# First feed-forward blocks issued ahead of a step's outputs, and weight splits moved from TensorE to ScalarE and DMA

**Trace summary.** How to read it: one execution, slowest core, us unless ns; L and a number is a source line. 1 busy time by engine, 2 the same in 40 slices (tenths; PEclk the granted TensorE clock), 3 DMA queues, 4 the chain that set the end, 5 groups by cost and what they waited for, 6 DMA issues and landing times.

```text
span 934.3 us, 14107 instructions
## 1 busy us (share of the span) xinstructions
PE 912.2 (98%) x5132; PEld 742.9 (80%) x5132; DVE 867.0 (93%) x1017; ACT 672.7 (72%) x849; POOL 143.9 (15%) x129
## 2 busy tenths in 40 slices
PE   8979899999999999999999999999999999999997
PEld 7757788877888778787888878888888888888886
DVE  6789899999999999999889999999999999999996
ACT  4599988887888888778898997565565555655553
POOL 0033322222222222222223221000000000000000
PEclk9998999999999999999999999999999999999999
DMA  8767632223222422310213385010010010000000
GB/s 272 214 135 187 128 87 65 61 59 89 55 57 57 119 66 68 90 46 18 85 48 140 107 197 99 4 68 1 1 67 1 1 68 1 34 0 1 35 1 34
DMA packets 42484, 66.97 MB, mean 72 GB/s; under 512 B 4784, under 2 KB 26288, under 8 KB 42416
## 3 DMA queue, kind: packets, MB, share of 16 engines
q1 hardware_dynamic: 38672, 56.97, 20.9%
q0 software_dynamic: 3168, 8.65, 5.6%
q10 hardware_dynamic: 576, 0.46, 0.2%
HBM read 47.19 MB, written 9.44 MB: 61 GB/s over the span
## 4 chain that ended last, share of the span: by engine, by line
PE 76%; DVE 11%; ACT 6%; issue 5%; POOL 1%; DMA 0%; DVEq 0%; ACTq 0%; POOLq 0%
PE PS L439 12%; PE PS L441 11%; PE PS L440 11%; PE PS L459 11%; PE PS L460 11%; PE PS L461 11%; PE PS L355 2%; DVE T L850 2%; DVE T L860 2%; PE PS L383 2%; PE PS L397 2%; DVE GL L865 1%; ACT T L577 1%; PE PS L336 1%; DVE T L842 1%
## 5 line engine op out<-in xcount | busy, mean ns | idle before, releaser
L439 PE MATMUL PS<-X,WH 128*128 128x512 f32 x576 | 229.4, 398 | 8.3 <-DMA WL<-w 4.4
L441 PE MATMUL PS<-X,WL 128*128 128x512 f32 x576 | 225.3, 391 | 0.0
L440 PE MATMUL PS<-X,WH 128*128 128x512 f32 x576 | 225.2, 391 | 0.0
L459 PE MATMUL PS<-GH,WH 128*128 128x512 f32 x570 | 222.4, 390 | 1.1 <-DVE GL L865 0.5
L460 PE MATMUL PS<-GL,WH 128*128 128x512 f32 x570 | 222.0, 389 | 0.0
L461 PE MATMUL PS<-GH,WL 128*128 128x512 f32 x570 | 221.8, 389 | 0.0
L607 ACT ACTIVATE GH<-T 128x1024 fp32r<-128x1024 f32 x96 | 101.5, 1057 | 131.3 <-DVE T L860 131.0
L208 POOL TENSOR_TENSOR T<-T 128x512 f32<-128x512 f32 x96 | 123.6, 1291 | 391.2 <-DVE T L850 127.2
L439 PEld LDWEIGHTS PS<-X,WH 128*128 128x128 f32 x576 | 108.5, 188 | 34.9 <-issue 5.9
L441 PEld LDWEIGHTS PS<-X,WL 128*128 128x128 f32 x576 | 108.5, 188 | 23.1
L459 PEld LDWEIGHTS PS<-GH,WH 128*128 128x128 f32 x570 | 107.1, 188 | 24.8 <-DVE GL L865 1.4
(11 more groups left out here) (85 smaller groups left out, 1037.8 us busy)
## 6 DMA issues: line engine op xcount, KB each, us to landing
LD<-akq SPq DMA_DIRECT2D x20, 448.0 KB, 4.1
RAW<-w SPq DMA_DIRECT2D x22, 384.0 KB, 5.0
WL<-w POOLq DMA_DIRECT2D x22, 384.0 KB, 5.9
X<-XA SPq DMA_DIRECT2D x42, 144.0 KB, 2.7
x<-XO SPq DMA_DIRECT2D x6, 768.0 KB, 4.4
QK<-x SPq DMA_DIRECT2D x6, 768.0 KB, 4.3
LD<-akq SPq DMA_DIRECT2D x20, 224.0 KB, 4.3
V<-v SPq DMA_DIRECT2D x21, 192.0 KB, 4.3
```

The costliest lines, as they stand in the source:

```text
L439: e.matmul(h, WH[:, f, wk], XH[:, b, k, :], start=k == 0, stop=False)
L440: e.matmul(h, WH[:, f, wk], XL[:, b, k, :], start=False, stop=False)
L441: last = e.matmul(h, WL[:, f, wk], XH[:, b, k, :], start=False, stop=k == KT - 1)
L459: e.matmul(bank[j], WH[:, f, wj], GH[:, b, :], start=start, stop=False)
```

**Timings so far.**

| | before |
|---|---|
| time, median of 3 runs | 936.12 us (935.39 to 936.39) |
| profiled execution | 936.02 us |
| its span | 934.3 us |
| granted TensorE clock, mean | 0.996 |
| TensorE busy | 912.2 us (98%) |
| VectorE busy | 867.0 us (93%) |
| ScalarE busy | 672.7 us (72%) |
| GpSimd busy | 143.9 us (15%) |
| `block_in` matmuls, three lines | 229.4, 225.2, 225.3 us busy |
| `block_out` matmuls, three lines | 222.4, 222.0, 221.8 us busy |
| chain that ended last | PE 76%, DVE 11%, ACT 6%, issue 5% |

**Computes.**

```python
# attention: batch 4, heads 8, 768 positions, head dim 48
state = np.zeros((B, H, D, D))
for t in range(S):
    state = alpha[:, :, t, :, None] * state + np.einsum('bhd,bhe->bhde', k[:, :, t], v[:, :, t])
    y[:, :, t] = np.einsum('bhd,bhde->bhe', q[:, :, t], state)
x = y.transpose(0, 2, 1, 3).reshape(3072, 384)
# first feed-forward: 384 -> 2048 -> 384
h = x @ w_in
P = a[0] + a[1] * h + a[2] * h**2 + a[3] * h**3
Q = 1.0 + abs(b[0]) * abs(h) + abs(b[1]) * h**2
x = (P / (Q + 1e-06)) @ w_out
# second feed-forward, same sizes, weights w_in2, w_out2
h = x @ w_in2
return (h * tanh(log(1 + exp(h)))) @ w_out2      # h > 20 uses h for the logarithm
```

**Change tried.** TensorE no longer splits weights. The first seven chunks are split by ScalarE and the adding DMA during the first steps, and the later ones are assigned to other blocks. The weight loads and the writes of `X` are reordered in SyncE's queue. The extra matmuls of `keep_warm` go from 26, 5 and 4 to 5, 6 and then 4, 3, 3 and 10 behind the four steps, and 4 before the first block. VectorE scans one step ahead instead of two. Blocks 0 and 1 come before the new state and the output of the fifth step, and blocks 2 and 3 use accumulator banks 0 and 1 for their hidden values. The first output comes after the sixth block instead of the seventh.

```diff
@@ -33,9 +33,9 @@
 AHEAD = 2 * COUPLES
 RATIONAL_EPS = 1e-6
 FREE = BLOCKS - FB
-BY_PE = 5
+AT_ONCE = 7
 LATER = {4: (9, 10, 11), 5: (12, 13, 14, 15)}
-SPLITS1 = {1: (5,), 3: (6, 7), 5: (8,), 7: (9, 10), 9: (11, 12), 11: (13, 14), 13: (15,)}
+SPLITS1 = {2: (7,), 3: (8,), 5: (9,), 7: (10, 11), 9: (12,), 11: (13, 14), 13: (15,)}
 SPLITS2 = {86: (0,), 88: (1,), 90: (2,), 92: (3,), 94: (4, 5), 96: (6, 7), 98: (8, 9), 100: (10, 11), 102: (12, 13),
            104: (14, 15)}
 BY_DVE = (0, 1, 2, 3, 4)
...
@@ -141,16 +140,14 @@
 
         def by_engine(m, f):
 
-            return f in BY_DVE if m else f < BY_PE
+            return m and f in BY_DVE
 
         def h_bank(n):
+            if n in (2, 3):
+                return bank[n - 2]
             if n < FREE:
                 return bank[3 + n % 2]
             return bank[3 + (n - FREE) % 5] if n < BLOCKS else bank[4 + n % 4]
...
@@ -187,9 +184,11 @@
             e.memset(CA[:, 5:6], 2.0).then_inc(S["consts"], 1)
 
             def add_raw(m, f):
-                e.wait_ge(S["w_neg"], FB - BY_PE + BY_DMA.index(f) + 1 if m else f - BY_PE + 1)
+                e.wait_ge(S["w_neg"], FB + BY_DMA.index(f) + 1 if m else f + 1)
                 e.dma_start(WL[:, f, :], w[m, f], accum_op=ALU.add).then_inc(s_wl[f], 16)
 
+            for f in range(AT_ONCE):
+                add_raw(0, f)
             for n in range(BLOCKS):
                 t1, t2, _, _ = work(n, 1)
                 e.wait_ge(S["h_k"], n + 1)
@@ -206,7 +205,7 @@
                 else:
                     e.wait_ge(S["g_made"], n // 2)
                 e.tensor_tensor(t2, t2, t1, ALU.mult).then_inc(S["q_made"], 1)
-                for f in SPLITS1.get({0: n + 1, 3: n}.get(n % SPT), ()):
+                for f in SPLITS1.get({0: n + 1, 2: n if n == 2 else None, 3: n}.get(n % SPT), ()):
                     add_raw(0, f)
                 for f in SPLITS2.get(n - 1, ()):
                     if f in BY_DMA:
@@ -271,17 +270,17 @@
             load_w(0, 3)
             e.dma_start(CF[:, :], coef.to_broadcast([P, 6])).then_inc(S["coef"], 16)
             load_v(4)
-            lay_x(0)
             load_w(0, 4)
+            load_w(0, 5)
             load_alpha(5)
             load_kq(5)
+            lay_x(0)
+            load_w(0, 6)
             lay_x(1)
-            load_w(0, 5)
+            load_w(0, 7)
             lay_x(2)
             lay_x(3)
             load_alpha(6)
-            load_w(0, 6)
-            load_w(0, 7)
             load_v(5)
             load_w(0, 8)
             for c in range(SPT, STEPS):
@@ -398,37 +397,25 @@
                                      SM[:, i, j, :], start=not carries(c) and j == 0, stop=j == PAIRS - 1)
                 m.then_inc(S["y_made"], 1)
 
...
             def block_in(n):
                 m, i, f = n // BLOCKS, n // FB, n % FB
                 b, h = i % 2, h_bank(n)
                 if m == 0:
-                    if f < BY_PE:
-                        e.wait_ge(S["w1_low"], max(f + 1, 4))
-                    else:
-                        e.wait_ge(s_wl[f], 16)
+                    e.wait_ge(s_wl[f], 16)
                     e.wait_ge(S["x_laid"], 96 * (i + 1) * SPT)
                     if n >= FREE + 5:
                         e.wait_ge(S["p_made"], n - 4)
                     elif n >= FREE + 2:
                         e.wait_ge(S["x_low"], STEPS)
-                    elif n >= 2:
+                    elif n >= 6:
                         e.wait_ge(S["p_made"], n - 1)
+                    elif n >= 4:
+                        e.wait_ge(S["p_made"], n - 3)
                 else:
                     if f in BY_DVE:
                         e.wait_ge(S["w_low"], BY_DVE.index(f) + 1)
                     else:
-                        e.wait_ge(s_wl[f], 16 if f < BY_PE else 32)
+                        e.wait_ge(s_wl[f], 32)
                     e.wait_ge(S["x2_low"], i - TILES + 1)
                     if n >= BLOCKS + 4:
                         e.wait_ge(S["w_made"], BLOCKS + (n - 4 - BLOCKS) // 2 + 1)
@@ -449,7 +436,7 @@
                     e.wait_ge(S["x2_out"], TILES)
                     e.wait_ge(S["p_made"], BLOCKS)
                 elif n == 0:
-                    e.wait_ge(S["w1_low"], BY_PE)
+                    e.wait_ge(S["p_made"], 4)
                 elif f == 0 and m == 0:
                     e.wait_ge(S["x2_out"], i)
                 elif f == 0 and m:
@@ -463,23 +450,34 @@
 
             e.wait_ge(S["ident"], 1)
             e.wait_ge(S["ones"], 1)
-            keep_warm(26)
+            keep_warm(5)
             for j in range(PAIRS):
                 e.matmul(Y4[:, j, :], IDENT[:, :], ONES[:, :], start=True, stop=True)
             transpose_k(0)
-            keep_warm(5)
+            keep_warm(6)
             for c in range(SPT + 1):
                 scores(c)
                 y_begin(c)
-                if c < SPT:
+                if c == SPT - 1:
+                    y_end(c)
+                    new_state(c)
+                elif c < SPT:
                     new_state(c)
                     y_end(c)
+                if c < SPT:
                     transpose_k(c + 1)
-                if c == 0:
-                    keep_warm(4)
-                for f in ((), (0,), (1,), (2, 3), ())[c]:
-                    split_w(f)
-            for n in range(0, BLOCKS, SPT):
+                    keep_warm((4, 3, 3, 10)[c])
+            keep_warm(4)
+            block_in(0)
+            block_in(1)
+            new_state(SPT)
+            y_end(SPT)
+            transpose_k(SPT + 1)
+            block_in(2)
+            scores(SPT + 1)
+            block_in(3)
+            y_begin(SPT + 1)
+            for n in range(SPT, BLOCKS, SPT):
                 c = SPT + n // SPT
                 if c < STEPS:
                     new_state(c)
@@ -487,21 +485,20 @@
                 if c + 1 < STEPS:
                     transpose_k(c + 1)
                 block_in(n)
-                if n == 0:
-                    split_w(4)
                 if n >= 6:
                     block_out(n - 6)
                 block_in(n + 1)
-                if n >= 5:
+                if n == SPT:
+                    block_out(0)
+                else:
                     block_out(n - 5)
                 if c + 1 < STEPS:
                     scores(c + 1)
                 block_in(n + 2)
-                if n >= 4:
+                if n > SPT:
                     block_out(n - 4)
                 block_in(n + 3)
-                if n >= 3:
-                    block_out(n - 3)
+                block_out(n - 3)
                 if c + 1 < STEPS:
                     y_begin(c + 1)
             for n in range(BLOCKS, BLOCKS + 6):
...
@@ -629,64 +622,75 @@
                              ACT.Copy, scale=-1.0).then_inc(S["out_copied"], 1)
 
             e.preload_act_table_set("natural_log_exp_and_others")
-            e.wait_ge(S["ident"], 1)
-            e.activation(MINUS[:, :], IDENT[:, :], ACT.Copy, scale=-1.0).then_inc(S["neg_ident"], 1)
             inverse_decay(0)
+            copy_kt(0)
             inverse_decay(1)
-            copy_kt(0)
-            inverse_decay(2)
             x_high(0)
             copy_kt(1)
             w_high(0, 0)
-            inverse_decay(3)
+            w_neg(0, 0)
+            inverse_decay(2)
+            w_high(0, 1)
             x_high(1)
             copy_kt(2)
-            w_high(0, 1)
-            inverse_decay(4)
-            w1_low(0)
+            w_neg(0, 1)
+            w_high(0, 2)
+            inverse_decay(3)
+            w_neg(0, 2)
             x_high(2)
             copy_kt(3)
-            w_high(0, 2)
             w_high(0, 3)
-            w1_low(1)
+            w_neg(0, 3)
+            inverse_decay(4)
+            w_high(0, 4)
             x_high(3)
             copy_kt(4)
-            w1_low(2)
             e.wait_ge(S["x_low"], SPT)
             for to, of in itertools.islice(x_place(SPT - 1), 3, 6):
                 e.dma_start(to.bitcast(F32), of.bitcast(F32)).then_inc(S["x_laid"], 16)
-            w1_low(3)
+            w_neg(0, 4)
+            w_high(0, 5)
             inverse_decay(5)
+            w_neg(0, 5)
             e.wait_ge(S["coef"], 16)
             e.activation(CA[:, 6:8], CF[:, 4:6], ACT.Abs).then_inc(S["abs_b"], 1)
-            w_high(0, 4)
-            for n in range(0, FREE, SPT):
+            for f in range(6, AT_ONCE):
+                w_high(0, f)
+                w_neg(0, f)
+            def split(n):
+                for f in SPLITS1.get(n, ()):
+                    w_high(0, f)
+                    w_neg(0, f)
+
+            rational(0)
+            rational(1)
+            x_high(SPT)
+            copy_kt(SPT + 1)
+            inverse_decay(SPT + 2)
+            invert(0)
+            split(2)
+            rational(2)
+            rational(3)
+            split(3)
+            for n in range(SPT, FREE, SPT):
                 c = SPT + n // SPT
-                if n:
```

(46 more changed lines are left out.)

**Estimate beforehand.** TensorE was taken to bound most of the span, and VectorE the start once extra matmuls went. An earlier first block (5.5 us) plus ScalarE's lost split (2 us) made 7.5 us, giving 928.5 us, range 922 to 934.

**Effect.** New time over old: 1.0096, so slower.

The changed kernel takes 944.97 us, median of 4 runs (944.36 to 945.67), against 936.11 us for the kernel before, also of 4 runs: ratio 1.0096, 95% interval 1.0082 to 1.0110. That is 8.9 us slower.

What follows compares the result with a forecast made beforehand.

Steps and rivals of the forecast that it cites:

- an earlier first block: Start of the feed-forward blocks: the first block was to begin at about 37 us, some 5.5 us earlier.
- a shorter stretch behind it: Behind the first block: ScalarE loses the split between the first two rationals, an estimated 2 us gained.
- the term from the fourth score mask: From the fourth mask to the first block: 9.5 to 10 us, against 10.74 before, since writes of X must land.
- The way to slower: Seven adding DMAs and earlier loads crowd full queues, X lands late, the clock falls: 940 us; slower had chance 0.07.
- The shorter chain of attention steps: First four steps, bound by VectorE: first mask at about 9.8 instead of 13.79 us, fourth at 27.1 instead of 31.65.

**Why the prediction was wrong.**

The prediction was 928.5 us, in a range of 922 to 934, from an earlier first block (5.5 us) and a shorter stretch behind it (2 us). The measured time is 944.97 us, 8.9 us slower than before.

**The main cause.** The first feed-forward block waits for its operand `X`, which DMAs write into place after the first four attention steps. Those writes came late, because seven 384 KB transfers from GpSimd (they add raw weights onto the negated high parts) now run beside them in the same 16 DMA engines; before, the first transfer of this kind was issued at 49.49 us, behind the start of the first block. TensorE, done with the attention steps at 36.8 us, stood still for 14.3 us, and the first block began at 51.13 us instead of 42.39. The rest, first block to end of span, took 891.5 us against 891.9 before, so the late start is the whole loss. Shown by taking the seven transfers away and nothing else (their chunks then lack the raw weights): the first block came at 39.36 us and the kernel took 933.06 us, 0.9961 of before. The delay goes with the bytes: up to the first block the engines moved 13.60 MB with the seven transfers and 10.66 MB without them, at 266 and 271 GB/s. It doesn't go with the busy share: with the transfers away and the old queue order the engines were also at nine tenths or more, from 3 to 46.5 us, and `X` had landed by 38.4.

**The order of the queue made it worse.** The change also put the loads of four weight chunks and of the sixth step's inputs ahead of the writes of `X` or between them in SyncE's queue. With the old order put back alone, the first block came at 43.20 us and the kernel took 938.04 us. But without the seven transfers the same reordering was worth only 0.9 us of the first block, so the order costs much only beside them. With the whole of the change's work done, neither remedy alone was faster than before: 938.04 us with the old order, 938.92 us with four of the seven transfers held back until `X` had landed. The two together were not run.

**The Trainium skill bears on this**, in "DMA: Bandwidth & Descriptors", section "Issuing engines are not separate DMA queues": DMAs started by scalar, sync or gpsimd end up on the same 16 engines and interleave. The traces agree: transfers from GpSimd's queue delayed writes from SyncE's queue by 11.8 us (the first block at 51.13 against 39.36), and the three writes that ScalarE issued landed 7.1 to 7.5 us after their issue instead of 2.7 to 3.3. The same section says that the time a sequencer needs to start a DMA is usually small beside the DMA itself. Here it was not small: six writes took SyncE 13.49 us to issue instead of 4.72, and one of them held the queue for 6.31 us and landed 18.9 us after its issue.

**The step of the prediction that failed** is the term from the fourth score mask (VectorE masks the scores once per attention step) to the first block. It stood at 9.5 to 10 us, taken over from the 10.74 us of before, with the words that the writes of `X` "still have to land". It measured 51.13 - 27.50 = 23.6 us. The prediction counted the time that TensorE saves when the splits move to DMA, but this term held nothing for the seven transfers that the move puts ahead of `X`. Nor was the 10.74 us a wait for `X`: before, TensorE had work without a pause from that mask up to 42.39 us, and `X` had landed at about 41.3 (the last of ScalarE's three writes was issued at 38.0 us and landed 3.3 later). Taking the seven transfers away and putting the old order back gave 38.42 - 27.64 = 10.8 us, and there TensorE did wait for `X`, 1.46 us. So without the transfers the size was about right, but that it equals the distance of before is luck.

**The way to slower was named and priced too low.** The prediction said that adding DMAs and earlier loads would crowd full queues and make `X` late, and that the clock would fall in the attention steps, at 940 us, and gave slower 0.07. The first part is what happened; the granted clock was 1.00 up to 40 us. The rows of the kernel before would have shown more: seven transfers are 2.75 MB, which at the 238 GB/s moved up to its first block take an estimated 11.6 us, and the engines' pauses there (slices at six tenths or less, from 21 to 25.5 and from 33 to 37.5 us) come to under 6 us.

**What was right.** The shorter chain of attention steps: the first score mask was forecast at 9.8 us and came at 9.92, the fourth at 27.1 and came at 27.50 (before: 13.79 and 31.65). TensorE was ready for block 0 at 36.8 us, where the forecast had its start at 37. The size of the 2 us behind the first block also came: with the transfers gone and the old order back, first block to end took 889.9 us, 2.0 less than before in one traced execution of each, and the kernel took 930.04 us, inside the range. The forecast put this gain to ScalarE, which loses a split between its first two rationals, and gave no working for it; no run shows that reason, and TensorE's own split between blocks 0 and 1 (44.55 to 46.19 us before) is gone too. In the changed kernel only 0.4 us of the gain shows. The rest is about what the clock cost: after the 14.3 us of standing still the granted clock was at 0.54 between 40 and 50 us, and the first eight matmuls of block 0 took 3.45 us from start to start, where eight at 0.23 us take 1.84, so 1.6 us more.

**Not the cause.** It is not the adding: the same bytes as plain loads took 944.87 us, the first block at 50.15 us. It goes with the number of early transfers: with three of the seven before `X` and four held back behind it, the first block came at 44.66 us, between 39.36 for none and 51.13 for seven, and the kernel took 938.92 us. How the engines share their time between a long queue of loads and a few small writes stays open.

**What to carry to other kernels.**

Work that is moved from a compute engine to DMA isn't free where the next stage waits for a transfer in the same stretch. Before counting the compute time as saved, add up the bytes of all transfers, from whichever queue, that run ahead of that transfer, and divide by the rate that the trace shows. A distance between "data ready" and "next stage begins" that is taken from a trace holds only for the transfers that it was measured beside, and only if it was the operand that the stage waited for. Here, small writes on which the next stage waits did better ahead of bulk loads in their queue, and better with bulk transfers held until they had landed.

**What was unexpected.**

The delay shows first in the issuing: in the changed kernel one write of `X` held SyncE's queue for 6.31 us, where the median write takes 0.60 us before, so everything behind it in the queue is late before it has even been issued. The first step's six writes took 13.49 us to issue; with the old queue order alone they took 7.11 us, without the seven transfers alone 7.06, and with both 4.77.

A plain 384 KB load from GpSimd took 1.5 us of the 16 engines (17.9% of 60 us for seven) against 2.06 for an adding one, and still delayed `X` almost as much, while SyncE's queue took 83.2% of the same 60 us, instead of 73.5%, for the same 12.52 MB. The bytes tell the delay better than the booked times.

TensorE's granted clock was 0.54 of full speed between 40 and 50 us, in which the engine had no matmul. Block 0 then began at the lower of the two levels, 1.2 GHz, with matmuls 0.43 us apart, and went on at 2.4 GHz, 0.23 us apart. Without the seven transfers the engine had been idle for 2.60 us before block 0, which also began at the lower level; with the old order too it had been idle for 1.46 us, and block 0 ran at the upper level from its first matmul.
